# Attention steps without filler products, the softmax guard on ScalarE, and another order of the first three MLP blocks

## The diff under test

The zero products (`FILL`) ahead of the transposes of the lone steps are gone, and four of the five in the second warming. For the lone steps and step 16 ScalarE adds the guard of 1e-9 to the row sums. Block 0, and the first block of each group, waits for the four parts of x_lo one depth at a time. Scores, turns and value products of steps 16 and 17 stand elsewhere in blocks 0 to 2, and the operations of the other engines with them. The splits of weight chunks 14 and 15 move from the lone steps to blocks 5 and 9.

```diff
-FILL = 96
+SPLIT_FIRST = 14
+SPLIT_ORDER = [*range(SPLIT_FIRST), *range(FB, FB + 6), FB - 2, *range(FB + 6, FB + 10), FB - 1, *range(FB + 10, W_CHUNKS)]
+SPLIT_LATE = {5: FB - 2, 9: FB - 1}
...
-WARM = (4, 5)
+WARM = (4, 1)
...
+TURN_AT = {s: at + 1 for s, at in SCORE_AT.items()}
+SCORE_AT[FIRST + 1] = 0
 SCORE_OF = {at: s for s, at in SCORE_AT.items()}
-TURN_AT = {s: at + 1 for s, at in SCORE_AT.items()}
 TURN_AT[FIRST] = 1
...
     def out_bank(s):
 
+        if s == FIRST - 1:
+            return sc_odd[:, 1, :]
         return y_bank[1 + s % 2] if early(s) else turned
...
-        def weight_chunk(c):
-            if c >= FB + STAGES:
-
-                sp.wait_ge(split_lo, c - STAGES + 1)
-            elif c >= STAGES + SPARE:
-                sp.wait_ge(split_lo, c - STAGES - SPARE + 1)
+        def weight_chunk(n):
+            c = SPLIT_ORDER[n]
+            users = [m for m in range(n) if slot_at(m) == slot_at(n)]
+            if users:
+
+                sp.wait_ge(split_lo, users[-1] + 1)
...
-        for s in range(FIRST):
+        for s in range(SPLIT_FIRST):
             weight_high(s)
             weight_low(s)
...
                 weight_low(FB + i)
+            if i in SPLIT_LATE:
+                weight_high(SPLIT_LATE[i])
+                weight_low(SPLIT_LATE[i])
...
             if early(s):
-
-                mm(dst[:, 0:FILL], zeros[:, 0:P], zeros[:, 0:FILL], True, True)
                 pe.wait_ge(exp_ready, s + 1)
...
-            if 2 <= s < FIRST:
+            if 2 <= s < FIRST - 1:
 
                 pe.wait_ge(xlo_ready, s - 1)
...
-            if f == 0:
-
-                pe.wait_ge(xlo_ready, READY[g])
...
             for k in range(KD):
+                if f == 0:
+
+                    pe.wait_ge(xlo_ready, READY[g] - KD + k + 1)
...
                 scores(SCORE_OF[i])
-            if i in TURN_OF:
+            if i in TURN_OF and i != 1:
                 turn(TURN_OF[i])
+            if i == 2:
+                values(TURN_OF[i])
             hidden(i)
-            if i in TURN_OF:
+            if i == 0:
+                turn(FIRST)
+            if i in TURN_OF and i != 2:
                 values(TURN_OF[i])
...
+        def sum_eps(s):
+
+            act.wait_ge(exp_ready, s + 1)
+            nc.scalar.activation(row_eps[0:QT, s % PROBS], row_sum[0:QT, s % PROBS], ACT.Identity,
+                                 bias=coef[0:QT, C_EPS:C_EPS + 1]).then_inc(sum_ready, 1)
...
-                act.wait_ge(split_lo, FB)
+                act.wait_ge(split_lo, SPLIT_FIRST)
...
             if 1 <= s <= FIRST:
                 out_of_psum(s - 1)
+            if s < FIRST:
+                sum_eps(s)
             if s >= 3:
                 x_high(s - 3)
+            if s == FIRST:
+                act.wait_ge(coef_ready, 3)
+                exponent(FIRST)
+                sum_eps(FIRST)
+            if s == FIRST + 1:
+                weight_high(FB)
...
-            if i in TURN_OF:
+            if i in TURN_OF and i > 2:
                 out_of_psum(TURN_OF[i])
...
-            if i in SCORE_OF:
+            if i in SCORE_OF and i:
                 exponent(SCORE_OF[i])
+            if i == 1:
+                x_high(FIRST)
             magnitude(i)
-            if i in TURN_OF:
+            if i == 0:
+                out_of_psum(FIRST)
+            if i in TURN_OF and i > 1:
                 x_high(TURN_OF[i])
...
             numerator(i)
+            if i == 0:
+                exponent(SCORE_OF[i])
+            if i == 1:
+                out_of_psum(TURN_OF[2])
...
-            dve.wait_ge(exp_ready, s + 1)
-            v.tensor_scalar(row_eps[0:QT, m], row_sum[0:QT, m], 1e-9, None, ALU.add).then_inc(eps_ready, 1)
-            dve.wait_ge(eps_ready, s + 1)
+            if s <= FIRST:
+
+                dve.wait_ge(sum_ready, s + 1)
+            else:
...
             v.reciprocal(row_inv[0:QT, m], row_eps[0:QT, m]).then_inc(inv_ready, 1)
...
                 row_max(SCORE_OF[i])
+            if i == 1:
+                row_inverse(FIRST + 1)
+                normalize(FIRST + 1)
+                x_low(FIRST)
             if i >= 1:
                 refine(i - 1)
                 quotient(i - 1)
-            if i in SCORE_OF:
+            if i in SCORE_OF and i:
                 row_inverse(SCORE_OF[i])
                 normalize(SCORE_OF[i])
-            if i in TURN_OF:
+            if i in TURN_OF and i > 1:
                 x_low(TURN_OF[i])
```

More of the change, by code:

```diff
@@ L290, in qk_landed, with place_of, slot_at @@
         return 16 * (s // (QK_SLOTS + QK_SPARE) + 1 if early(s) else FIRST // (QK_SLOTS + QK_SPARE) + (s - FIRST) // QK_SLOTS + 1)
+    def place_of(c):
+        return SPLIT_ORDER.index(c)
+    def slot_at(n):
+        return n % (STAGES + SPARE) if n < SPLIT_FIRST else n % STAGES
     def slot_of(c):
-        return c % (STAGES + SPARE) if c < FB else c % STAGES
+        return slot_at(place_of(c))
     def staged(c):
@@ L300, in landed @@
     def landed(c):
-        return 16 * (c // (STAGES + SPARE) + 1 if c < FB else FB // (STAGES + SPARE) + (c - FB) // STAGES + 1)
+        return 16 * sum(slot_at(n) == slot_of(c) for n in range(place_of(c) + 1))
     def star_w(k, f):
@@ L351, in program @@
     exp_ready = sem("exp_ready")
+    eps_made = sem("eps_made")
+    sum_ready = sem("sum_ready")
     eps_ready = sem("eps_ready")
@@ L437, in program @@
     ONE_EPS = float(np.float32(1.0) + np.float32(1e-6))
-    NA, AB, C_ONE = 6, 10, 12
+    NA, AB, C_ONE, C_EPS = 6, 10, 12, 13
     def alone(eng):
@@ L526, in _ @@
             weight_chunk(3 + s)
-        weight_chunk(FIRST + 2)
-        weight_chunk(FIRST + 3)
         for i in range(NI):
@@ L532, in _ @@
                 next_inputs(SCORE_OF[i])
-            if STAGES + FIRST + i < W_CHUNKS:
-                weight_chunk(STAGES + FIRST + i)
+            if SPLIT_FIRST + STAGES + i < W_CHUNKS:
+                weight_chunk(SPLIT_FIRST + STAGES + i)
             if i == 5:
@@ L850, in hidden @@
             if i < FB:
-                pe.wait_ge(split_lo, i + 1)
+                pe.wait_ge(split_lo, place_of(i) + 1)
             if i >= 2:
@@ L865, in down @@
             if i < FB:
-                pe.wait_ge(split_lo, FB + i + 1)
+                pe.wait_ge(split_lo, place_of(FB + i) + 1)
             w = slice((FB + f) * CHUNK, (FB + f + 1) * CHUNK)
@@ L1235, in _ @@
         nc.scalar.preload_act_table_set("natural_log_exp_and_others")
+        act.wait_ge(eps_made, 1)
         for s in range(FIRST + 3):
@@ L1245, in _ @@
                 nc.scalar.activation(coef[:, AB:AB + 2], coef[:, 4:6], ACT.Abs).then_inc(coef_ready, 1)
-        act.wait_ge(coef_ready, 3)
-        exponent(FIRST)
         for i in range(NI):
@@ L1267, in _ @@
             numerator(i)
+            if i == 0:
+                exponent(SCORE_OF[i])
+            if i == 1:
+                out_of_psum(TURN_OF[2])
             if i >= 1:
                 g_high(i - 1)
-            if i < FB and i % 2 == 0:
+            if 0 < i < FB and i % 2 == 0:
                 weight_high(FB + i)
@@ L1327, in _ @@
         v.memset(zeros[:], 0.0).then_inc(zeros_made, 1)
+        v.memset(coef[:, C_EPS:C_EPS + 1], 1e-9).then_inc(eps_made, 1)
         for m in range(PROBS):
@@ L1360, in row_inverse @@
             m = s % PROBS
-            dve.wait_ge(exp_ready, s + 1)
-            v.tensor_scalar(row_eps[0:QT, m], row_sum[0:QT, m], 1e-9, None, ALU.add).then_inc(eps_ready, 1)
-            dve.wait_ge(eps_ready, s + 1)
+            if s <= FIRST:
+                dve.wait_ge(sum_ready, s + 1)
+            else:
+                dve.wait_ge(exp_ready, s + 1)
+                v.tensor_scalar(row_eps[0:QT, m], row_sum[0:QT, m], 1e-9, None, ALU.add).then_inc(eps_ready, 1)
+                dve.wait_ge(eps_ready, s - FIRST)
             v.reciprocal(row_inv[0:QT, m], row_eps[0:QT, m]).then_inc(inv_ready, 1)
@@ L1637, in _ @@
                 scaled_values(s - 3)
-            if s + 1 < FIRST:
+            if s + 1 <= FIRST:
                 row_max(s + 1)
@@ L1648, in _ @@
         dve.wait_ge(coef_ready, 3)
-        row_max(FIRST)
         row_inverse(FIRST)
```

## The computation

```python
def _attn_ref(q, k, v, n_sink, window):            # 2 x 8 heads x 768 x 64
    scores = scale * np.matmul(q, k.transpose(0, 1, 3, 2))
    ...
    keep = is_sink | in_window                     # 4 sinks, a window of 128
    scores = np.where(keep, scores, -1000000000.0)
    scores = scores - np.max(scores, axis=-1, keepdims=True)
    a = np.exp(scores)
    a = a / (np.sum(a, axis=-1, keepdims=True) + 1e-09)
    return np.matmul(a, v).astype(np.float32)

def _moe_ref(x, w_in, w_out, a, b):                # 1536 x 512, 512 x 2048, 2048 x 512
    h = x @ w_in
    h2 = h * h
    h3 = h2 * h
    P = a[0] + a[1] * h + a[2] * h2 + a[3] * h3
    Q = 1.0 + np.abs(b[0]) * np.abs(h) + np.abs(b[1]) * h2
    g = P / (Q + 1e-6)
    return (g @ w_out).astype(np.float32)
```

## The kernel as it stood

| | |
|---|---|
| median of 3 runs | 446.9 us |
| the profiled execution's own time | 447.17 us |
| its span | 445.4 us |
| TensorE busy in the span | 430.7 us, 97% |
| VectorE, ScalarE, GpSimd busy | 79%, 64%, 59% |
| TensorE busy, 20 to 25 us / 40 to 45 / 45 to 50 / 50 to 55 us | 5.00 / 3.65 / 3.62 / 3.97 us |
| granted TensorE clock, 20 to 25 us / 45 to 50 / 50 to 55 us | 1.00 / 1.00 / 0.66 |
| VectorE busy, 20 to 25 us / 50 to 55 us | 4.84 / 4.89 us |

### Profiler output for the unedited kernel

The page is one execution under the profiler, slowest core; times in us unless marked ns, Lnnn a source line. Parts: engine busy times, 40 slices in busy tenths (PEclk is TensorE's granted clock), DMA queues, the critical chain, the costliest instruction groups (busy, mean ns, idle before and its releaser), DMA issues.

```text
span 445.4 us, 8515 instructions
## 1 busy us (share of the span) xinstructions
PE 430.7 (97%) x2730; PEld 347.8 (78%) x2731; DVE 353.7 (79%) x1012; ACT 284.1 (64%) x723; POOL 263.6 (59%) x297
## 2 busy tenths in 40 slices
PE   8998799999999999999999999999999999999994
PEld 7676678778887777777878777877788898979973
DVE  2997888898778978899977878999877699872454
ACT  4775777677676766776677675756577567763300
POOL 6995676776787543555444454543678866558301
PEclk9999899999999999999999999999999999999999
DMA  7987233593112222111211211100064200004001
GB/s 214 299 273 211 59 99 104 164 294 88 40 46 56 101 58 57 58 34 53 59 56 63 94 30 30 52 1 1 1 212 147 68 1 24 1 11 133 0 25 49
DMA packets 30077, 37.52 MB, mean 84 GB/s; under 512 B 3536, under 2 KB 21968, under 8 KB 30032
## 3 DMA queue, kind: packets, MB, share of 16 engines
q1 hardware_dynamic: 29552, 35.39, 26.5%
q0 software_dynamic: 480, 1.57, 1.1%
HBM read 29.87 MB, written 7.08 MB: 83 GB/s over the span
## 4 chain that ended last, share of the span: by engine, by line
PE 85%; DVE 9%; issue 3%; ACT 1%; POOL 1%; POOLq 0%; DVEq 0%
PE y L775 31%; PE sc_odd L775 30%; PE sc_even L775 11%; PE turned L775 6%; PE turned L816 5%; PE sc_even L883 1%; DVE h_num L1407 1%; DVE h_num L1417 1%; DVE prob L1354 1%; DVE sc_odd L1401 1%; DVE h_den L1398 1%; DVE h_num L1415 1%; PE y L816 1%; DVE prob L1371 1%; ACT h_num L1193 0%
## 5 line engine op out<-in xcount | busy, mean ns | idle before, releaser
L657 POOL TENSOR_SCALAR h_den<-h_inv,coef 128x384 f32<-128x384 f32 x64 | 48.9, 764 | 134.9 <-ACT h_inv L1186 134.6
L775 PE MATMUL sc_odd<-x_hi,w_hi 128*128 128x384 f32 x256 | 91.1, 356 | 1.7 <-DVE x_lo L1387 1.3
L775 PE MATMUL sc_odd<-x_hi,w_lo 128*128 128x384 f32 x256 | 86.9, 339 | 0.0
L775 PE MATMUL sc_odd<-x_lo,w_hi 128*128 128x384 f32 x256 | 86.6, 338 | 0.0
L775 PE MATMUL y<-w_hi,g_hi 128*128 128x512 f32 x192 | 80.2, 418 | 0.9 <-POOL g_lo L665 0.9
L775 PE MATMUL y<-w_lo,g_hi 128*128 128x512 f32 x192 | 75.4, 393 | 0.0
L775 PE MATMUL y<-w_hi,g_lo 128*128 128x512 f32 x192 | 75.3, 392 | 0.0
L660 POOL TENSOR_TENSOR h_den<-h_den,h_inv 128x384 f32<-128x384 f32 x64 | 68.1, 1065 | 5.3
L665 POOL TENSOR_TENSOR g_lo<-h_num,g_hi 128x384 fp32r<-128x384 f32 x64 | 65.2, 1019 | 3.2 <-ACT g_hi L1203 3.2
L1175 ACT ACTIVATE h_inv<-h_den,coef 128x384 f32<-128x384 f32 x64 | 39.5, 617 | 42.2 <-POOL h_den L660 41.8
L1131 ACT ACTIVATE prob<-prob,neg_max 112x244 f32<-112x244 f32 (+1 forms) x112 | 53.2, 479 | 16.3 <-DVE neg_max L1354 16.3
(11 more groups left out here) (234 smaller groups left out, 839.9 us busy)
## 6 DMA issues: line engine op xcount, KB each, us to landing
qk<-ah SPq DMA_DIRECT2D x40, 178.0 KB, 2.4
stage<-wh SPq DMA_DIRECT2D x24, 256.0 KB, 3.6
vs<-ah SPq DMA_DIRECT2D x48, 128.0 KB, 2.9
sw<-w SPq DMA_DIRECT2D x16, 256.0 KB, 3.0
result<-zeros SPq DMA_DIRECT2D x1, 3072.0 KB, 12.4
x_dram<-x2s SPq DMA_DIRECT2D x12, 256.0 KB, 2.4
spare<-wh SPq DMA_DIRECT2D x8, 256.0 KB, 4.1
qk_spare<-ah SPq DMA_DIRECT2D x8, 178.0 KB, 4.1
```

The source lines that it names most:

```text
L657: nc.gpsimd.tensor_scalar(h_den[:, s], u, coef[:, AB + 1:AB + 2], coef[:, AB:AB + 1], ALU.mult, ALU.add).then_inc(lin_ready, 1)
L775: return nc.tensor.matmul(dst, lhsT, rhs, start=start, stop=stop)
```

## Expected

TensorE has no idle time after 60 us, so gains before it reach the end nearly whole: terms sum to 9.2 us, about 1 us may be taken back, giving 438.7 us, range 434.5 to 444.0.

## On the chip

New time over old: 0.984, so faster.

The changed kernel takes 439.26 us (median of four executions) against 446.45 us for the kernel before in the same set of runs: ratio 0.984, 95% interval 0.9811 to 0.9868, some 7.2 us faster. One of the four took 446.78 us, for a reason that no trace shows, and is left out of the ratio; the others took 438.90 to 439.39. The profiled execution took 439.39 us with a span of 437.6 us, 7.8 us shorter than the span before.

The account below looks back on a forecast made before the run.

Parts of the forecast that it names:

- The way to end slower that the forecast feared most: Lone steps without zeros: TensorE's clock falls, a 1.7 us step becomes some 2.6, time 449 us; chance of slower 0.08.
- The lone steps: Attention steps before block 0: without zero products and VectorE's guard, ScalarE paces at 1.8 us; 12 full steps give 3.6 us.
- the weight of VectorE: Lone steps before the change: VectorE paces almost as closely as TensorE, its guard lasting 0.81 us instead of 0.17.
- The reciprocal: VectorE in the lone steps: expected not to be held beside GpSimd's weight subtraction as the guard was; no separate size.
- The start: Second warming: loses 8 of 10 zero products of 2.74 us, 2.2 us; scores soon wait for maxima, so 1.3 us counted.
- Block 0 by depth: Block 0's twelve products waited for the last x_lo; with waits by depth nine run earlier, 1.7 us.
- The new order: Before block 2: step 17's normalizing and step 16's x_lo go ahead of the quotient they stood behind, about 2 us.
- The clock: Block 2: took 3.60 us at a lowered clock, 1.2 us more than block 0; half of that counted, 0.6 us.
- The later splits: The two later weight splits and GpSimd's pace, fourteen splits before block 0's magnitude, may take back 1 us.

## Looking back

### Why the prediction was right, and where its terms were off

The forecast was 438.7 us, faster, and the kernel took 439.26. The main cause of the gain is that TensorE's own work paced the lone attention steps and lost the zero products: a full step fell from 2.13 to 1.87 us, and with the zero products alone put back the kernel took 442.68 us, 3.4 us more. The rest is a sum of smaller pieces, all in the first 60 us. The way to end slower that the forecast feared most, a fall of TensorE's clock in the lone steps without the zero products, did not come: the granted clock stayed at 1.00 there.

*The lone steps, forecast 3.6 us from 1.8 us a step with ScalarE as the pacer.* Right in size: 3.4 us came back when the zero products were restored, though 0.46 of them were a wait ahead of step 8 behind another operation. The pacer was off: TensorE and ScalarE are both full now (14.96 and 14.71 of 14.98 us), and where the guard was put back on VectorE, which left ScalarE busy for only 6.62 of 7.44 us in steps 8 to 11, these steps still took 1.86 us each, TensorE without a gap. So was the weight of VectorE. It was nearly as busy as TensorE before (16.51 of 17.06 us), but much of that was standing: with the guard alone put back on VectorE the kernel took 440.42 us, 1.2 more, and with guard and zero products 442.82, hardly more than with the zero products alone. A busy share that holds waiting isn't a bound.

*The reciprocal would not be held as the guard was.* Right: none of the 56 reciprocals took over 0.168 us. The Trainium skill, page "SBUF — State Buffer", section "Who interferes with whom", says that `tensor_scalar` can enter a mode that takes the port pair shared with GpSimd, and that an operation with one SBUF input outside such modes doesn't contend. The trace agrees: additions that take 0.16 us when free lasted up to 1.05 us before, those held longest ending with GpSimd's subtraction, and the reciprocals, with their one input, were never held.

*The start, forecast 1.3 us.* With the longer warming put back the kernel took 440.60 us, 1.3 more. The figure is right partly by luck. The zero products taken away were worth 0.83 us at step 4 there (the ten took 1.82 us, not 2.74 as in the kernel before); the rest came from one operation on four coefficients that GpSimd held in that run and not in the changed kernel. The kernel before had it held too. Timelines before and then after:

```profile
14.60 1.03 DVE L1646 TENSOR_SCALAR coef<-coef 128x4 f32<-128x4 f32 x1
...
16.92 0.67 PE L775 MATMUL sc_even<-qk 64*112 64x244 f32 x4 [0.64 <-DVE neg_max L1354]
```

```profile
12.39 0.16 DVE L1688 TENSOR_SCALAR coef<-coef 128x4 f32<-128x4 f32 x1
```

The maximum that step 8 waited for stood behind that operation on VectorE, and TensorE idled 0.64 us there; in the changed kernel it did not wait at this place. So some 0.6 us of the gain by step 8 belong to no term of the forecast. With one profile of each kernel it stays open whether the change or chance brought them.

*Block 0 by depth, forecast 1.7 us.* Right: with the wait for the whole of x_lo put back TensorE idled 1.64 us ahead of block 0, and block 3 came 1.65 us later counted from the scores of step 16; that kernel took 441.71 us.

*The new order, forecast 2 us.* This is the step that was mis-sized. From the end of block 0 to the start of block 3 it took 13.52 us instead of 14.96; 0.2 of these 1.4 us are the clock's in block 2, counted below. Putting the old order back gives some 1.4 us at equal clock, though the time itself, 441.73 us with a wide interval, settles nothing. So the order brought 1.2 to 1.4 us. The forecast put what ended the wait before block 2, the normalizing of step 17 and the x_lo of step 16 behind it, ahead of the quotient, and did not ask what else the new order puts ahead of block 2. The longest waits of TensorE ahead of block 2, before and then after (who waited for whom: total us, times, longest):

```profile
PE turned L816 <- DVE x_lo L1387: 1.6, 1, 1.6
```

```profile
PE turned L828 <- DVE x_lo L1429: 1.0, 1, 1.0
PE turned L789 <- ACT prob_t L1165: 0.6, 1, 0.6
```

The chain from that x_lo to block 2, before and then after:

```profile
50.79 0.20 DVE x_lo L1387
...
51.03 0.67 PE turned L816 x4
51.70 3.60 PE sc_odd L775 x12
```

```profile
42.08 0.19 DVE x_lo L1429
...
42.32 0.62 PE turned L828 x4
...
42.96 0.54 ACT prob_t L1165
...
43.55 1.01 PE turned L789 x8
44.56 3.39 PE sc_odd L789 x12
```

The x_lo came as forecast, 4.9 us after the end of block 0 instead of 6.9. But step 17's value products now stand ahead of block 2 and no longer behind it: TensorE waited 0.62 us for ScalarE to copy the transposes out of PSUM and then made these products (1.01 us; 0.54 before). From the x_lo to the first product of block 2 it took 2.2 us instead of 0.4, and block 2 came only 0.3 us sooner after block 0 (7.07 us instead of 7.35). What was won shows behind block 2, mainly in the value products that no longer stand there. Nor could block 2 have begun much sooner, for the quotient had become later. The timeline after:

```profile
39.87 1.29 POOL L659 TENSOR_TENSOR w_lo<-stage,w_hi 128x512 fp32r<-128x512 f32 x1
...
40.37 0.82 DVE L1404 TENSOR_SCALAR row_eps<-row_sum 112x2 f32<-112x2 f32 x1
...
43.42 0.61 DVE L1449 SCALAR_TENSOR_TENSOR h_num<-h_num,coef,sc_odd 128x384 f32<-128x384 f32 x1
```

Step 17 kept its guard on VectorE, and just this one was held by a weight subtraction, 0.82 us; the normalizing, the x_lo and the quotient all stand behind it. Block 0's quotient ended at 44.03, 6.6 us after block 0 instead of 5.5 before, 0.46 us ahead of block 2's first product.

*The clock, forecast 0.6 us.* Not earned: block 2 took 3.39 us, 0.2 less than before. *The later splits, 1 us given back.* Small by the traces; no run took this part out. The one stretch after 60 us where TensorE lost time to speak of that it had not lost before is 75 to 80 us, 4.63 of 5 us busy, after GpSimd, with one split more to do, had been busy 4.84 of 5, and 0.3 us of block 3's gain is missing at the end.

So the order brought 0.6 to 0.8 us less than forecast, the clock 0.4 and the zero products at least 0.2 less, while the splits took some 0.7 us less than allowed for and some 0.6 us came from the coefficient operation, which was in no term. The time came within 0.6 us of the forecast because these errors partly offset each other, and that is luck.

### What to carry to other kernels

Filler work on an engine that has no gap is a cost (here 0.25 us a step of the 0.39 that it took), however useful it was when the engine waited; look at the engine's idle time in that stretch, not at the reason why the filler was put there. Before an engine's busy share is taken for a bound, take out what it spends standing inside an instruction: two engines near 100% need not be two bounds. And when a wait is moved out of the way, follow the new order to the place that waited: ask what now stands ahead of it there, and what the engine that does the moved work first will do later.

### What the runs showed that was not expected

TensorE's busy share in a slice of 5 us did not tell what its clock would do. With the guard back on VectorE, and in the changed kernel, windows from 40 to 50 us:

```profile
40.00:45.00 5.00, 3.40 (x27) 2.39 (x27) 4.24 (x9) 4.17 (x11) 4.08 (x5) 1.00 0.18 54
45.00:50.00 5.00, 4.97 (x31) 4.11 (x31) 4.85 (x13) 3.57 (x10) 2.79 (x3) 1.00 0.10 16
```

```profile
40.00:45.00 5.00, 3.38 (x28) 2.23 (x27) 4.83 (x10) 3.77 (x10) 3.24 (x4) 0.85 0.15 52
45.00:50.00 5.00, 5.00 (x23) 4.33 (x21) 4.86 (x14) 3.68 (x11) 3.28 (x4) 0.81 0.33 92
```

TensorE was busy 3.40 and 3.38 of 5 us, the waits ahead of block 2 were alike too (0.98 and 0.62 us; 0.99 and 0.62), and the clock stayed at 1.00 in one and fell in the other. Where it fell, products of 384 columns started 0.32 us apart instead of 0.17, about the ratio of the clock's two levels, 1.2 and 2.4 GHz. What decides it is left open.

The cost of a short operation can hang on its moment: one VectorE operation on four coefficients took 0.16 us in the changed kernel and 0.93 us in the kernel that has the very same lone steps but the old order of blocks, as GpSimd's subtraction had or hadn't begun. With a later transfer ahead of it, this moved all that followed by 1.5 us. In four of the eight profiles, that of the kernel before among them, it was held, for 0.80 to 1.03 us; in the other four it took 0.16 to 0.25.
